# Reordering the two ends of a Fourier stage between two dense stages, on one core

## The chip, the core and the metric

The kernel runs on one core of one Trainium2 chip. TensorE (PE in the rows) does matrix products, VectorE (DVE), ScalarE (ACT) and GpSimd (POOL) do element-wise work, and SyncE (SP) issues every transfer. The metric is the time of one execution on the device in microseconds (us); lower is better. All arithmetic is fp32: each product is made of three matmuls of numbers that are split into a high and a low part (`_hi`, `_lo`).

## The reference

Three modules run one after the other on 8 batches of 576 tokens with 512 features. The third one is this (cut):

```python
def _moe2_ref(x, w_ch1, w_ch2):
    X = np.fft.fft(x, axis=1)
    X = np.fft.fft(X, axis=2)
    u = x + np.real(X)
    mu = np.mean(u, axis=-1, keepdims=True)
    var = np.mean((u - mu) ** 2, axis=-1, keepdims=True)
    un = (u - mu) / np.sqrt(var + 1e-06)
    ch = np.maximum(un @ w_ch1, 0.0) @ w_ch2
    return u + ch
```

Ahead of it stand an attention over 8 heads (softmax of q and k apart) and a gated MLP: relu(xk w_k) squared, times w_v, times a sigmoid gate.

## The kernel before, in words

There are three stages, each a queue per engine that is written out by hand; an engine takes its instructions in that order, and semaphores hold it back.

The **first stage** does attention and the gated MLP, batch by batch, each batch in two halves of 288 tokens. A half ends with `gated` (line 1185): `x2o` = product times gate. POOL then makes sums and differences of feature halves (`fold_features`, `x2f`, L1457 and L1458), and SP stores both to scratch tensors in DRAM (`store_x2`, L445 and L447).

The **Fourier stage** takes 8 batches. SP loads a batch of `x2f` (`x2fT`, L476) and of `x2` (`x2T`, L473), 1152 KB each. DVE and POOL fold the tokens (`fold_tokens` makes `ed`, L348; `fold_class` makes `fold` for four classes, L358); ACT takes the high part (`split_fold`, `g_hi`, L945), POOL the rest (`fold_lo`, `g_lo`, L1507). That is done one batch ahead. TensorE then does, for a batch, eight `features(i)` of 12 matmuls (`g` by `feat` into `y`) and six `tokens(q)` of 12 matmuls (`seq` by `y`), with six groups of four transposes of `x2T` (`turn_x2`, L747) in between. ACT and DVE copy each `y` out of PSUM (`y_hi` L1005, `y_lo` L1295); `features(i)` for i from 4 on waits for the `y_lo` that is four back plus one, and `tokens(1)` for all eight. DVE adds up the output (`mix`, `add_u`: `ds`, `ub`), SP stores it to `u_scratch` (L524).

The **last stage** is an MLP over 9 blocks of 512 rows of `u_scratch`: SP loads `un` (`load_un`, L528), DVE normalizes it (`norm(n, x)`, x from 0 to 4: two pairs of statistics, the aggregate, small steps on the reciprocal root with one step on ACT, the scaling L1344), TensorE transposes it (`turn`, L737), ACT and DVE split it (`unT_hi` L989, `unT_lo` L1350), and then 16 `up(f)` and 16 `down(f)` of 12 matmuls follow.

The weights of the last stage (16 chunks of `w_ch1`, 16 of `w_ch2`, 256 KB each) are loaded raw into stage buffers, split by ACT (L409) and by DVE or POOL (L418, `chunk_hi`, `chunk_lo`). Before the change all of `w_ch1` is split in the first and the last batch of the Fourier stage, and `w_ch2` from the last batch on; TensorE waits for all of `w_ch1` ahead of the first block (`chunks_ready(pe, W1_READY)`). The middle six batches are a hardware loop.

Of the kernel before, what the change touches and what calls it, by code (L numbers as in the profile page):

```python
# [24 lines left out]
P = 128  # L25
# [7 lines left out]
def build(nc, q, k, v, mu_k, mu_r, w_k, w_v, w_r, w_ch1, w_ch2, ident_in, dft_feat, dft_seq, x2_dram, x2f_dram, u_dram, out):  # L33
# [85 lines left out]
    w2a_hi = sb(root, "w2a_hi", [P, NA, D], F32R)  # L119
    wide = ExitStack()  # L120
    stage_wide = sb(wide, "stage_wide", [P, NA, CH])
    wide.close()
    w2a_lo = sb(root, "w2a_lo", [P, NA, D], F32R)
# [18 lines left out]
    NM = 8  # L142
    w2b_hi, w2b_lo = (sb(root, f"w2b_{x}", [P, NM, D], F32R) for x in ("hi", "lo"))
    un = sb(root, "un", [P, NJ, D])
    unT_hi, unT_lo = (sb(root, f"unT_{x}", [P, NC, BLK], F32R) for x in ("hi", "lo"))
    w2c_hi, w2c_lo = (sb(root, f"w2c_{x}", [P, NH - NA - NM, D], F32R) for x in ("hi", "lo"))
    h_hi, h_lo = (sb(root, f"h_{x}", [P, RING, BLK], F32R) for x in ("hi", "lo"))
# [22 lines left out]
    for c in range(NC):  # L170
        for n in range(0, F2, CH):
            chunks.append((w_ch1[c * P:(c + 1) * P, n:n + CH], w1_hi[:, c, n:n + CH], w1_lo[:, c, n:n + CH]))
    W1_READY = len(chunks)
# [4 lines left out]
    for f in range(NH):  # L178
        hi, lo = w2(f)
        chunks.append((w_ch2[f * P:(f + 1) * P, :], hi, lo))  # L180
    W2A_READY = W1_READY + NA
# [3 lines left out]

    SLOTS = 2 + NS
    WIDE = 2 + NA
    slot_of = [n if n < SLOTS else n % 2 for n in range(ALL_READY)]
    slot_of[SLOTS:K_READY] = [0, 1, 5, 6, 1]
    for i in range(W1_READY - DFT_READY):  # L190
        slot = (i - 10 if i >= 10 else i) % WIDE
        slot_of[DFT_READY + i] = slot if slot < 2 else SLOTS + slot - 2
# [7 lines left out]
    stage_in = [sem(f"stage_in{i}") for i in range(2 + NS + NA)]  # L200
# [99 lines left out]
    def chunk_cols(n):  # L300
        src, hi, lo = chunks[n]
        parts, cols = hi.shape[0], 1
        for x in hi.shape[1:]:
            cols *= x
        slot = slot_of[n]
        if slot < 2:
            raw = stage[0:parts, slot, 0:cols]
        elif slot < SLOTS:
            raw = stage_more[0:parts, slot - 2, 0:cols]
        else:  # L310
            raw = stage_wide[0:parts, slot - SLOTS, 0:cols]
# [4 lines left out]
    def chunk_pair(first, x):  # L316
        steps = (4, 6, 8, 9, 10) if first else (1, 3, 5, 8, 10)
        if x not in steps:
            return range(0)
        at = DFT_READY + (0 if first else 10) + 2 * steps.index(x)  # L320
        return range(at, at + 2)
# [84 lines left out]
    def chunk_hi(n):  # L406
        src, raw, hi, lo = chunk_cols(n)
        nc.scalar.wait_ge(stage_in[slot_of[n]], DMA * loads[n])
        nc.scalar.copy(hi, raw).then_inc(chunk_hi_done, 1)  # L409

    def chunk_lo(n, e=None):
# [3 lines left out]
        if W1_READY <= n < W1_READY + NA:  # L415
            e.wait_ge(chunk_lo_done[0], W1_READY // 2)
            e.wait_ge(chunk_lo_done[1], W1_READY // 2)
# [6 lines left out]
    def _(sp):  # L424
# [47 lines left out]
        def load_x2T(b):  # L472
            sp.dma_start(x2T[:], x2_dram[b]).then_inc(x2T_in, DMA)  # L473

        def load_x2fT(b):
            sp.dma_start(x2fT[:], x2f_dram[b]).then_inc(x2fT_in, DMA)  # L476

        def batch(b, load):
# [5 lines left out]
            if isinstance(b, int) and b == B - 1:  # L484
# [3 lines left out]
                for p in range(2):  # L488
                    sp.wait_ge(x2f_stored[p], DMA * 2)
# [27 lines left out]
        for c in range(NC):  # L517
            sp.wait_ge(x2_stored[c], DMA * 2 * B)
        for p in range(2):
            sp.wait_ge(x2f_stored[p], DMA * 2 * B)  # L520
# [9 lines left out]
        def fourier(b, first, last):  # L530
            if last:
                all_stored(sp, 1)
                sp.wait_ge(g_hi_done, CLS * B)
                sp.wait_ge(g_lo_done, CLS * B)
                load_un(0)
                for n in range(W1_READY, W1_READY + 2):
                    chunk_load(sp, n)
            if first:
                for n in range(DFT_READY + WIDE, DFT_READY + 10):
                    chunk_load(sp, n)  # L540
            if b < B - 2:
                sp.wait_ge(sum_done, b + 2)
                sp.wait_ge(diff_done2, b + 2)
                load_x2fT(b + 2)
            for q in range(NT):
                if last and q == 2:
                    for n in range(W1_READY + 2, W1_READY + NA):
                        chunk_load(sp, n)
# [4 lines left out]
            if first:  # L553
                for n in range(DFT_READY + 10, W1_READY):
                    chunk_load(sp, n)

        for b in range(B):
            fourier(b, b == 0, b == B - 1)
# [11 lines left out]
        sp.wait_ge(ds_ready, NT * B)  # L570
        load_ures(0)
        all_stored(sp, B)
        for n in range(W2A_READY, ALL_READY):
# [10 lines left out]
        mlp(0, True, False)  # L584
        with sp.Fori(1, NB - 1) as n:
            mlp(n, False, False)
        mlp(NB - 1, False, True)
# [6 lines left out]
    def _(pe):  # L594
# [136 lines left out]
        def turn(n, js):  # L731
            for j in js:
                after(pe, unT_free, NJ * n + (j - 1))
                if j == 0:
                    pe.wait_ge(un_ready, n + 1)
                for c in range(NC):
                    mm = pe.transpose(bank[6 + j % 2][:, c * P:(c + 1) * P], un[:, j, c * P:(c + 1) * P], ident[:])  # L737
                mm.then_inc(unT_full, 1)

        def fourier(b, last):  # L740
# [10 lines left out]
            def features(i):  # L751
# [4 lines left out]
                if i == 2 and isinstance(b, int) and b == 0:  # L756
# [42 lines left out]
        fourier(0, False)  # L799
        with pe.Fori(1, B - 1) as b:  # L800
            fourier(b, False)
        fourier(B - 1, True)

        def mlp(n, first, last):
            pe.wait_ge(unT_free, NJ * n + NJ)
            if first:
                pe.wait_ge(u_added, NT * B)
                chunks_ready(pe, W1_READY)

            def up(f):
                after(pe, h_free, NH * n + (f - 1))
                for kc in range(NC):
# [4 lines left out]
            def down(f):  # L818
                pe.wait_ge(h_free, NH * n + (f + 1))
                if first:  # L820
                    chunks_ready(pe, max(W2A_READY, W1_READY + f + 1))
# [30 lines left out]
    def _(act):  # L852
# [124 lines left out]
        act.wait_ge(x2_made, 8 * B)  # L977
# [6 lines left out]
        def turn_hi(n, js):  # L984
            for j in js:
# [3 lines left out]
                act.copy(unT_hi[:, :, j * P:(j + 1) * P], bank[6 + j % 2][:].rearrange("p (c n) -> p c n", c=NC)).then_inc(unT_hi_done, 1)  # L989

        def fourier(b, first, last):
# [5 lines left out]
            def w1_chunks(x):  # L997
                if first or last:
                    for n in chunk_pair(first, x):
                        chunk_hi(n)  # L1000

            for i in range(TILES):
# [3 lines left out]
                w1_chunks(i)  # L1006
            for q in range(NT):
# [595 lines left out]
```

## Time and profile before

| what | value |
|---|---|
| median of three runs (lowest, highest) | 1708.96 us (1707.31, 1709.76) |
| the profiled execution, its own time | 1709.41 us |
| its span, first to last instruction | 1707.6 us |
| TensorE busy | 1605.5 us, 94% of the span |
| VectorE, ScalarE, GpSimd busy | 794.5, 488.4, 342.3 us |
| mean granted TensorE clock | 0.976 of full speed (2.4 GHz) |

In a profile, an engine's busy time says little by itself; what counts is which engine's idle time stands on the chain that ends last, and what ended it. TensorE runs at one of two clocks, 1.2 or 2.4 GHz; the granted clock of a stretch is given as a share of the higher one, so 0.50 is the lower one throughout.

### The profile page before, as it was taken

The page shows a single profiled execution, that of the slowest core. Times are in us where ns is not written, and L with a number is a line of the kernel's source. Part 1 is how long each engine was busy: PE and PEld are TensorE (multiplying, and loading weights), DVE is VectorE, ACT ScalarE, POOL GpSimd, SP SyncE. Part 2 cuts the span into 40 slices and gives each one's busy share as a digit, 9 for nine tenths or more (in the row PEclk, how much of TensorE's full clock was granted, in tenths as well). Part 3 has the DMA queues.
Part 4 walks back from the last instruction along what each step waited for, and adds up shares of the span by engine and source line. Part 5 has one row for each costly group of instructions (what it writes and reads, how often), then busy time and mean ns, then how long its engine had stood idle before and what let it go on. Part 6 is the DMA issues. An engine that isn't in the chain of part 4 may idle for free.

```text
span 1707.6 us, 26149 instructions
## 1 busy us (share of the span) xinstructions
PE 1605.5 (94%) x9776; PEld 1439.8 (84%) x9776; DVE 794.5 (47%) x1353; ACT 488.4 (29%) x916; POOL 342.3 (20%) x213
## 2 busy tenths in 40 slices
PE   3799999999999999889979999999999999999998
PEld 3698989898989898889977888888888888888887
DVE  6867675758585845368872222222222213121211
ACT  3444444444444443334443111111111111111100
POOL 2242323323231314466631000000000000000000
PEclk8899999999999999879998999999999999999999
DMA  7432313140404002455643020202020202010100
GB/s 155 124 96 57 88 52 96 42 108 30 111 28 111 28 28 74 138 192 183 203 137 122 0 75 1 74 0 74 0 74 0 74 0 74 0 61 13 35 15 25
DMA packets 163921, 119.32 MB, mean 70 GB/s; under 512 B 119141, under 2 KB 136742, under 8 KB 161830
## 3 DMA queue, kind: packets, MB, share of 16 engines
q1 hardware_dynamic: 163878, 118.74, 23.7%
q8 instruction: 28, 0.46, 0.1%
q14 instruction: 15, 0.12, 0.0%
HBM read 80.96 MB, written 37.75 MB: 70 GB/s over the span
## 4 chain that ended last, share of the span: by engine, by line
PE 71%; DVE 12%; issue 6%; DMA 4%; ACT 4%; POOL 1%; SPq 1%; DVEq 0%; ACTq 0%; POOLq 0%
PE bank L296 22%; PE bank L297 22%; PE bank L298 22%; DMA x2T<-x_scratch 3%; DVE sq_lo L1204 2%; DVE sq L1210 2%; PE bank L644 2%; DVE kmix L1171 1%; PE bank L747 1%; ACT kn L861 1%; DVE qmax L1097 1%; PE bank L737 1%; DVE kvn L1091 1%; PE bank L633 1%; ACT relu L909 1%
## 5 line engine op out<-in xcount | busy, mean ns | idle before, releaser
L1407 DVE SCALAR_TENSOR_TENSOR h_lo<-bank,h_hi 128x512 fp32r<-128x512 f32 x144 | 99.6, 692 | 574.7 <-ACT h_hi L1031 574.7
L1031 ACT ACTIVATE h_hi<-bank 128x512 fp32r<-128x512 f32 x144 | 86.2, 598 | 660.6 <-PE bank L298 660.6
L296 PE MATMUL bank<-unT_hi,w_hi 128*128 128x512 f32 x576 | 224.8, 390 | 1.4 <-DVE unT_lo L1350 1.4
L298 PE MATMUL bank<-unT_hi,w_lo 128*128 128x512 f32 x576 | 224.6, 390 | 0.0
L297 PE MATMUL bank<-unT_lo,w_hi 128*128 128x512 f32 x576 | 224.5, 390 | 0.0
L296 PE MATMUL bank<-sq_hi,wv_hi 128*128 128x288 f32 x512 | 161.7, 316 | 27.1 <-DVE sq_lo L1204 25.5
L296 PE MATMUL bank<-xk_hi,wk_hi 128*128 128x288 f32 x512 | 158.7, 310 | 2.5 <-DVE sq L1210 1.4
L297 PE MATMUL bank<-xk_lo,wk_hi 128*128 128x288 f32 x512 | 153.2, 299 | 0.0
L298 PE MATMUL bank<-xk_hi,wk_lo 128*128 128x288 f32 x512 | 153.0, 299 | 0.0
L297 PE MATMUL bank<-sq_lo,wv_hi 128*128 128x288 f32 x512 | 152.3, 298 | 0.0
L298 PE MATMUL bank<-sq_hi,wv_lo 128*128 128x288 f32 x512 | 152.2, 297 | 0.0
L1210 DVE SCALAR_TENSOR_TENSOR sq<-bank,relu 128x288 f32<-128x288 f32 x128 | 58.0, 453 | 162.1 <-ACT relu L909 161.2
L296 PEld LDWEIGHTS bank<-sq_hi,wv_hi 128*128 128x128 f32 x512 | 97.0, 189 | 38.0 <-DVE sq_lo L1204 35.1
L296 PEld LDWEIGHTS bank<-unT_hi,w_hi 128*128 128x128 f32 x576 | 108.5, 188 | 24.3 <-DVE unT_lo L1350 1.8
L297 PEld LDWEIGHTS bank<-unT_lo,w_hi 128*128 128x128 f32 x576 | 108.5, 188 | 22.6
L298 PEld LDWEIGHTS bank<-unT_hi,w_lo 128*128 128x128 f32 x576 | 108.4, 188 | 22.5
L296 PE MATMUL bank<-w2b_hi,h_hi 128*128 128x512 f32 x288 | 112.0, 389 | 0.0
L297 PE MATMUL bank<-w2b_lo,h_hi 128*128 128x512 f32 x288 | 112.0, 389 | 0.0
L298 PE MATMUL bank<-w2b_hi,h_lo 128*128 128x512 f32 x288 | 112.0, 389 | 0.0
L901 ACT CAST sq_hi<-sq 128x288 fp32r<-128x288 f32 x128 | 55.4, 433 | 180.4 <-DVE sq L1210 180.4
L296 PEld LDWEIGHTS bank<-xk_hi,wk_hi 128*128 128x128 f32 x512 | 97.9, 191 | 5.3 <-DVE sq L1210 2.8
L1204 DVE TENSOR_TENSOR sq_lo<-sq,sq_hi 128x288 fp32r<-128x288 f32 x128 | 87.2, 681 | 30.7 <-ACT sq_hi L901 29.8
(165 smaller groups left out, 3608.2 us busy)
## 6 DMA issues: line engine op xcount, KB each, us to landing
kn<-in_k SPq DMA_DIRECT2D x64, 144.0 KB, 3.2
qn<-in_q SPq DMA_DIRECT2D x64, 144.0 KB, 3.3
vn<-in_v SPq DMA_DIRECT2D x64, 144.0 KB, 3.5
x_scratch<-x2o SPq DMA_DIRECT2D x64, 144.0 KB, 1.9
x2f_scratch<-x2f SPq DMA_DIRECT2D x32, 288.0 KB, 2.6
x2fT<-x2f_scratch SPq DMA_DIRECT2D x8, 1152.0 KB, 6.1
x2T<-x_scratch SPq DMA_DIRECT2D x8, 1152.0 KB, 7.5
u_scratch<-ub SPq DMA_DIRECT2D x48, 192.0 KB, 2.2
```

The lines of the kernel that those rows point to most:

```text
L296: nc.tensor.matmul(out_, l_hi, r_hi, start=first, stop=False)
L297: nc.tensor.matmul(out_, l_hi, r_lo, start=False, stop=False)
L298: return nc.tensor.matmul(out_, l_lo, r_hi, start=False, stop=last)
L633: mm = pe.transpose(misc(u)[:, c * TOK:(c + 1) * TOK], qn[:, t, 2 * c:2 * c + 2, :].rearrange("p h d -> p (h d)"), ident[0:TOK, 0:TOK])
L644: pe.matmul(misc(u)[:, 0:HALF], kvn[:, c], qT[:, c, h * HALF:(h + 1) * HALF], start=True, stop=True).then_inc(misc_full[u[0]], 1)
L737: mm = pe.transpose(bank[6 + j % 2][:, c * P:(c + 1) * P], un[:, j, c * P:(c + 1) * P], ident[:])
L747: mm = pe.transpose(x_bank(q)[0:TOK, c * P:(c + 1) * P], x2T[:, c, 2 * TOK * j + g:2 * TOK * (j + 1):2], ident[:])
L901: act.copy(sq_hi[:, f % RING], sq[:, f % 2]).then_inc(sq_hi_done, 1)
L1031: act.activation(h_hi[:, f % RING], bank[4 + f % 2][:], ACT.Relu).then_inc(h_hi_done, 1)
L1204: dve.tensor_tensor(sq_lo[:, f % RING], sq[:, f % 2], sq_hi[:, f % RING].bitcast(F32), ALU.subtract).then_inc(sq_lo_done, 1)
L1210: dve.scalar_tensor_tensor(out=sq[:, f % 2], in0=bank[4 + f % 2][:, 0:HALF], scalar=0.0, in1=relu1[:], op0=ALU.max, op1=ALU.mult).then_inc ...
L1407: dve.scalar_tensor_tensor(out=h_lo[:, f % RING], in0=bank[4 + f % 2][:], scalar=0.0, in1=h_hi[:, f % RING].bitcast(F32), op0=ALU.max, op1 ...
```

## The change

The Fourier stage's loop is written out, so that each batch can differ. At its start, POOL makes `g_lo` of batch 0 ahead of `fold_features` of the last half, SP issues the second `x2fT` load early and the first `x2T` load ahead of the last stores of `x2o` and `x2f`, and the wait for those stores moves from SP to DVE's first `add_u`. The `w_ch1` and `w_ch2` chunks leave the first and last batch: six of them are loaded and split in batches 1 to 6, one a batch, and 26 inside the first block of the last stage, two or three for each f (`mlp_chunks`), out of a new 12-slot buffer `late`; TensorE waits for each group of them where it is used. At its end, `load_un(0)` is written at the end of batch 6, `norm(0, x)` stands between the `y_lo` of batch 7, the first transposes of `un` stand ahead of `tokens(5)`, and all four use four different PSUM banks.

The core of the diff:

```diff
-    NM = 8
+    NM = 6
+    NL = 12
...
+    late = sb(wide, "late", [P, NL, CH])
...
+    add_w1(0)
+    add_w2(range(0, 2))
+    IN_FOURIER = len(chunks)
+    add_w1(1)
+    add_w2(range(2, 6))
+    add_w1(2)
+    add_w2(range(6, 10))
+    add_w1(3)
+    LATE_USED = len(chunks)
+    add_w2(range(10, NH))
     ALL_READY = len(chunks)
...
+    def mlp_chunks(f):
+        at = IN_FOURIER + (3 * f if f < 2 else 2 * f + 2)
+        return range(at, min(at + (3 if f < 2 else 2), ALL_READY))
+
+    def turn_bank(n, j):
+        return bank[(6, 7, 2, 3)[j] if isinstance(n, int) and n == 0 else 6 + j % 2]
...
 
         def load_x2T(b):
+            for c in range(NC):
+                sp.wait_ge(x2_stored[c], DMA * 2 * (b + 1))
             sp.dma_start(x2T[:], x2_dram[b]).then_inc(x2T_in, DMA)
...
         def load_x2fT(b):
+            for p in range(2):
+                sp.wait_ge(x2f_stored[p], DMA * 2 * (b + 1))
             sp.dma_start(x2fT[:], x2f_dram[b]).then_inc(x2fT_in, DMA)
...
         batch(B - 1, False)
-        wait_full(sp, last_use("gate1", 3))
-        wait_full(sp, last_use("gate1", 2))
-        for n in range(DFT_READY, DFT_READY + WIDE):
+        for n in range(DFT_READY, DFT_READY + 2):
             chunk_load(sp, n)
-        store_x2(B - 1, 1)
-
-
-        sp.wait_ge(sq_used, 2 * NF * B)
-        load_x2T(0)
         sp.wait_ge(sum_done, 1)
         sp.wait_ge(diff_done2, 1)
         load_x2fT(1)
-        for c in range(NC):
-            sp.wait_ge(x2_stored[c], DMA * 2 * B)
-        for p in range(2):
-            sp.wait_ge(x2f_stored[p], DMA * 2 * B)
+
+
+        sp.wait_ge(sq_used, 2 * NF * B)
+        sp.wait_ge(x2_made, 8 * B)
+        load_x2T(0)
+        store_x2(B - 1, 1)
...
+        def fourier(b, last):
             if b < B - 2:
                 sp.wait_ge(sum_done, b + 2)
                 sp.wait_ge(diff_done2, b + 2)
                 load_x2fT(b + 2)
+            if last:
+                sp.wait_ge(even_ready, 2 * B)
+                sp.wait_ge(odd_ready, 2 * B)
+                for n in range(IN_FOURIER + 2, IN_FOURIER + 6):
+                    chunk_load(sp, n)
             for q in range(NT):
-                if last and q == 2:
-                    for n in range(W1_READY + 2, W1_READY + NA):
-                        chunk_load(sp, n)
                 store_u(b, q)
+                if q == 1 and 1 <= b <= IN_FOURIER - DFT_READY:
+                    chunk_load(sp, DFT_READY + b + 1)
                 if not last and q == 3:
                     sp.wait_ge(x_full, NT * b + NT)
                     load_x2T(b + 1)
-            if first:
-                for n in range(DFT_READY + 10, W1_READY):
-                    chunk_load(sp, n)
+                if last and q == 4:
+                    sp.wait_ge(x_full, NT * B)
+                    for n in range(IN_FOURIER + 6, IN_FOURIER + 11):
+                        chunk_load(sp, n)
+            if b == B - 2:
+                all_stored(sp, 1)
+                sp.wait_ge(sum_done, B)
+                sp.wait_ge(diff_done2, B)
+                load_un(0)
 
         for b in range(B):
-            fourier(b, b == 0, b == B - 1)
+            fourier(b, b == B - 1)
...
+        for n in range(IN_FOURIER + 11, IN_FOURIER + 14):
             chunk_load(sp, n)
-
-        def mlp(n, first, last):
-            if not first:
-                store_out(n - 1)
-                load_ures(n)
+        sp.wait_ge(unT_full, NJ)
+        load_un(1)
+        for n in range(IN_FOURIER + 14, ALL_READY):
+            chunk_load(sp, n)
...
-                after(pe, unT_free, NJ * n + (j - 1))
+                if isinstance(n, int) and n == 0:
+                    pe.wait_ge(*((u_added, NT * (B - 1) + (j + 3)) if j < 2 else (ds_ready, NT * B - 1)))
+                else:
+                    after(pe, unT_free, NJ * n + (j - 1))
                 if j == 0:
                     pe.wait_ge(un_ready, n + 1)
...
-                if i >= TILES - 2:
+                if i >= TILES - 2 and b > 0:
                     turn_x2(i - (TILES - 2))
             for q in range(NT):
+                if last and q == NT - 1:
+                    turn(0, range(1))
                 tokens(q)
+                if q == 0 and b == 0:
+                    turn_x2(0)
+                    turn_x2(1)
                 if 1 <= q < NT - 1:
                     turn_x2(q + 1)
             if last:
-                pe.wait_ge(u_added, NT * b + JT + 1)
-                turn(0, range(NJ))
-
-        fourier(0, False)
-        with pe.Fori(1, B - 1) as b:
-            fourier(b, False)
-        fourier(B - 1, True)
+                turn(0, range(1, NJ))
+
+        for b in range(B):
+            fourier(b, b == B - 1)
...
+                if first and f < 2:
+                    pe.wait_ge(u_added, NT * B - (1 - f))
+                if first and f in w1_ready:
+                    chunks_ready(pe, w1_ready[f])
...
+                if i == 6 and 1 <= b <= IN_FOURIER - DFT_READY:
+                    chunk_hi(DFT_READY + b - 1)
+                if last and i == 3:
+                    roots(0)
             for q in range(NT):
+                if last and q == NT - 1:
+                    act.wait_ge(g_lo_done, CLS * B)
...
+            if b == 0 and q == 0:
+                for c in range(NC):
+                    dve.wait_ge(x2_stored[c], DMA * 2 * B)
+                for p in range(2):
+                    dve.wait_ge(x2f_stored[p], DMA * 2 * B)
...
+                if last and i < 3:
+                    if i == 2:
+                        dve.wait_ge(norm_step, 2)
+                    norm(0, i)
+                if last and i in (4, 5):
+                    norm(0, i - 1)
+                if i == 7 and 1 <= b <= IN_FOURIER - DFT_READY and b % 2 == 1:
+                    chunk_lo(DFT_READY + b - 1)
             for q in range(NT):
+                if last and q == NT - 1:
+                    dve.wait_ge(g_lo_done, CLS * B)
+                    dve.wait_ge(odd_ready, 2 * B)
+                    turn_lo(0, range(NJ))
                 mix(b, q)
                 add_u(b, q)
...
+        def fourier(b):
+            if b + 1 < B:
+                fold_tokens(pool, b + 1, 1)
+                for c in (2, 3):
+                    fold_class(pool, b + 1, c)
+            if 1 <= b <= IN_FOURIER - DFT_READY and b % 2 == 0:
+                chunk_lo(DFT_READY + b - 1)
+            if b + 1 < B:
+                for c in range(CLS):
...
-        fold_features(2 * B - 1)
         wait_full(pool, last_use("gate1", 3))
         for c in range(CLS):
             fold_lo(0, c)
+        fold_features(2 * B - 1)
...
+        for n in range(IN_FOURIER, ALL_READY):
```

What the queues look like, at three places. **POOL at the border of the first stage and the Fourier stage**, before (`x2f` is `fold_features` of the last half):

```order
L348 TENSOR_TENSOR ed<-x2fT 128x4x288 x2
L358 TENSOR_TENSOR fold<-ed 128x4x145
L358 TENSOR_TENSOR fold<-ed 128x4x144 x3
L1457 TENSOR_TENSOR x2f<-x2o 128x288
L1458 TENSOR_TENSOR x2f<-x2o 128x288
L1457 TENSOR_TENSOR x2f<-x2o 128x288
L1458 TENSOR_TENSOR x2f<-x2o 128x288
L1507 TENSOR_TENSOR g_lo<-fold,g_hi 128x4x145
L1507 TENSOR_TENSOR g_lo<-fold,g_hi 128x4x144 x3
L348 TENSOR_TENSOR ed<-x2fT 128x4x288
```

and with the change:

```order
L363 TENSOR_TENSOR ed<-x2fT 128x4x288 x2
L373 TENSOR_TENSOR fold<-ed 128x4x145
L373 TENSOR_TENSOR fold<-ed 128x4x144 x3
L1516 TENSOR_TENSOR g_lo<-fold,g_hi 128x4x145
L1516 TENSOR_TENSOR g_lo<-fold,g_hi 128x4x144 x3
L1466 TENSOR_TENSOR x2f<-x2o 128x288
L1467 TENSOR_TENSOR x2f<-x2o 128x288
L1466 TENSOR_TENSOR x2f<-x2o 128x288
L1467 TENSOR_TENSOR x2f<-x2o 128x288
L363 TENSOR_TENSOR ed<-x2fT 128x4x288
```

The four `g_lo` of batch 0 moved ahead of the four `x2f`. **SP's queue at the same border**, before:

```order
L404 DMA stage<-in_moe_w_ch 128x512 x2
L404 DMA stage_wide<-in_moe_w_ch 128x512 x4
L445 DMA x_scratch<-x2o 128x288 x2
L447 DMA x2f_scratch<-x2f 256x1x288
L445 DMA x_scratch<-x2o 128x288 x2
L447 DMA x2f_scratch<-x2f 256x1x288
L473 DMA x2T<-x_scratch 128x2304
L476 DMA x2fT<-x2f_scratch 128x2304
```

and with the change:

```order
L419 DMA stage<-in_moe_w_ch 128x512 x2
L496 DMA x2fT<-x2f_scratch 128x2304
L491 DMA x2T<-x_scratch 128x2304
L461 DMA x_scratch<-x2o 128x288 x2
L463 DMA x2f_scratch<-x2f 256x1x288
L461 DMA x_scratch<-x2o 128x288 x2
L463 DMA x2f_scratch<-x2f 256x1x288
L496 DMA x2fT<-x2f_scratch 128x2304
```

Both loads moved ahead of the stores. **DVE's queue in batch 7**, the last of the Fourier stage; before (`w_lo` is a chunk of `w_ch1`; `un` is first touched behind the second sum of the tokens part):

```order
L1295 TENSOR_TENSOR y_lo<-bank,y_hi 73x2x130
L1295 TENSOR_TENSOR y_lo<-bank,y_hi 72x2x130
L418 TENSOR_TENSOR w_lo<-stage,w_hi 128x512
L1295 TENSOR_TENSOR y_lo<-bank,y_hi 72x2x130 x2
L418 TENSOR_TENSOR w_lo<-stage_wide,w_hi 128x512
L1295 TENSOR_TENSOR y_lo<-bank,y_hi 72x2x130 x2
```

and with the change, from the last `ub` of batch 6 on:

```order
L1328 TENSOR_TENSOR ub<-bank,ds 96x255
L1306 TENSOR_TENSOR y_lo<-bank,y_hi 73x2x130
L1337 BN_STATS stats<-un 128x6 x2
L1306 TENSOR_TENSOR y_lo<-bank,y_hi 72x2x130
L1337 BN_STATS stats<-un 128x6 x2
L1306 TENSOR_TENSOR y_lo<-bank,y_hi 72x2x130
L1341 BN_AGGR mv<-stats 128x2 x4
L1344 TENSOR_SCALAR nrm<-mv 128x4
L1306 TENSOR_TENSOR y_lo<-bank,y_hi 72x2x130 x2
L1348 RECIPROCAL nrm<-nrm 128x4
```

The statistics of `un` moved from behind the sums of the tokens part into the `y_lo` steps, right behind the first of them; the chunks left. In SP's queue the load of `un` keeps its place, between the last store of batch 6 and the chunk loads of batch 7.

## Rows read from the trace of the kernel before

**Rows 1.** Stretches: us; busy PE, PEld, DVE, ACT, POOL; granted clock; DMA share; GB/s.
```profile
716.59:754.86 38.27, 27.26 (x192) 26.71 (x193) 21.71 (x38) 12.27 (x27) 34.16 (x22) 0.70 0.53 179
754.86:774.67 19.81, 19.81 (x193) 19.78 (x193) 14.20 (x35) 7.71 (x18) 8.59 (x7) 0.88 0.77 249
774.67:867.76 93.09, 89.40 (x963) 88.68 (x962) 75.00 (x177) 38.58 (x90) 59.21 (x35) 1.00 0.54 178
867.76:903.33 35.57, 23.68 (x211) 21.77 (x209) 25.57 (x65) 14.23 (x31) 6.75 (x5) 0.80 0.55 180
903.33:910.27 6.94, 6.94 (x25) 5.63 (x25) 1.29 (x2) 1.63 (x3) 0.64 (x1) 0.79 0.00 0
```
**Rows 2.** Waits of PE, whole program: total, times, longest us.
```profile
PE bank L296 <- DVE y_lo L1295: 6.7, 2, 4.1
...
PE bank L747 <- DMA x2T<-x_scratch: 4.4, 6, 0.9
PE bank L296 <- POOL g_lo L1507: 4.3, 1, 4.3
PE bank L296 <- DVE ds L1303: 4.3, 3, 3.1
```
**Rows 3.** Timeline of PE at the end of the Fourier stage.
```profile
897.47 1.94 PE L737 MATMUL bank<-ident,un 128*128 128x128 f32 x8 [4.96 <-DVE un L1344]
...
903.33 0.79 PE L296 MATMUL bank<-unT_hi,w_hi 128*128 128x512 f32 x1 [1.40 <-DVE unT_lo L1350]
```
**Rows 4.** Stretches of PE alone: us, busy, count, granted clock, DMA share.
```profile
720.92:725.30 4.38, 4.38 (x36) 0.50 1.04 365
738.68:754.86 16.18, 16.18 (x76) 0.51 0.55 172
754.86:759.50 4.64, 4.64 (x40) 0.50 0.92 311
784.11:793.06 8.95, 8.95 (x79) 1.00 0.34 93
```
**Rows 5.** Timeline of POOL at the stage border: start, us, operation, idle before.
```profile
716.37 0.79 POOL L1457 TENSOR_TENSOR x2f<-x2o 128x288 f32<-128x288 f32 x1 [19.95 <-DVE x2o L1185]
...
719.36 5.54 POOL L1507 TENSOR_TENSOR g_lo<-fold,g_hi 128x580 fp32r<-128x580 f32 x4
```
**Rows 6.** Timeline of ACT at the same place: the last g_hi.
```profile
713.10 0.67 ACT L945 CAST g_hi<-fold 128x576 fp32r<-128x576 f32 x1
```
**Rows 7.** Timeline of DVE, batch 0, batch 7 and the tail.
```profile
728.59 1.36 DVE L348 TENSOR_TENSOR ed<-x2fT 128x1152 f32<-128x1152 f32 x1 [3.63 <-DMA x2fT<-x2f_scratch]
...
869.82 0.75 DVE L1295 TENSOR_TENSOR y_lo<-bank,y_hi 73x260 fp32r<-73x260 f32 x2
...
887.57 1.28 DVE L1321 BATCH_NORM_STATS2 stats<-un 128x6 f32<-128x512 f32 x2
...
890.21 0.37 DVE L1325 BATCH_NORM_AGGREGATE mv<-stats 128x2 f32<-128x6 f32 x4
...
894.42 0.16 DVE L1332 RECIPROCAL nrm<-nrm 128x4 f32<-128x4 f32 x1
...
895.41 1.91 DVE L1344 TENSOR_SCALAR un<-un,mv,nrm 128x512 f32<-128x512 f32 x4
```
**Rows 8.** Timeline of SP, issues at the stage border and before batch 7's chunks.
```profile
720.26 0.62 SPq L473 DMA_DIRECT2D x2T<-x_scratch  x1
...
870.48 0.41 SPq L528 DMA_DIRECT2D un<-u_scratch  x1
```
**Rows 9.** Transfers between 866 and 880 us: count, KB, us to landing.
```profile
x2T<-x_scratch SPq DMA_DIRECT2D x1, 1152.0 KB, 7.4
un<-u_scratch SPq DMA_DIRECT2D x1, 1024.0 KB, 8.2
```
**Rows 10.** Timeline of SP inside the first block: chunk loads.
```profile
909.92 20.33 SPq L404 DMA_DIRECT2D stage<-in_moe_w_ch  x10
```
**Rows 11.** All nine loads of un: us to landing.
```profile
DMA to landing us min/median/max: 5.9/7.7/8.2
```

More of the change, by code:

```diff
@@ L118, in build @@
     NA = 4
[L119 to L123, printed above, removed]
+    w2a_hi, w2a_lo = (sb(root, f"w2a_{x}", [P, NA, D], F32R) for x in ("hi", "lo"))
     two = ExitStack()
@@ L199, in build @@
     filled = sem("filled")
-    stage_in = [sem(f"stage_in{i}") for i in range(2 + NS + NA)]
+    stage_in = [sem(f"stage_in{i}") for i in range(2 + NS + NL)]
     chunk_hi_done = sem("chunk_hi_done")
@@ L310, in chunk_cols @@
         else:
-            raw = stage_wide[0:parts, slot - SLOTS, 0:cols]
+            raw = late[0:parts, slot - SLOTS, 0:cols]
         if len(hi.shape) == 3:
@@ L1010, in fourier @@
                     split_fold(b + 1, q)
-                w1_chunks(TILES + q)
-                if last and q == 4:
-                    roots(0)
             if last:
-                turn_hi(0, range(NJ))
-        fourier(0, True, False)
-        with act.Fori(1, B - 1) as b:
-            fourier(b, False, False)
-        fourier(B - 1, False, True)
-        act.wait_ge(u_added, NT * B)
-        act.wait_ge(pq_full, NT * B)
-        all_stored(act, B)
+                turn_hi(0, range(1, NJ))
+        for b in range(B):
+            fourier(b, b == B - 1)
         def mlp(n, first, last):
@@ L1031, in mlp @@
                 act.activation(h_hi[:, f % RING], bank[4 + f % 2][:], ACT.Relu).then_inc(h_hi_done, 1)
-                if first and f < 6:
-                    for c in range(W2A_READY + 2 * f, W2A_READY + 2 * f + 2):
+                if first:
+                    for c in mlp_chunks(f):
                         chunk_hi(c)
@@ L1309, in add_u @@
             after(dve, u_stored[q % NU], DMA * u_uses(b, q))
+            if b == 0 and q == 0:
+                for c in range(NC):
+                    dve.wait_ge(x2_stored[c], DMA * 2 * B)
+                for p in range(2):
+                    dve.wait_ge(x2f_stored[p], DMA * 2 * B)
             x = x_bank(q)
@@ L1409, in mlp @@
                                          op1=ALU.subtract).then_inc(h_free, 1)
-                if first and f < 6:
-                    chunk_lo(W2A_READY + 2 * f + (W2A_READY % 2))
+                if first:
+                    for c in mlp_chunks(f):
+                        if c % 2 == 0:
+                            chunk_lo(c)
                 if not last:
@@ L1508, in fold_lo @@
                                ALU.subtract).then_inc(g_lo_done, 1)
-        def fourier(b, first, last):
-            def w1_chunks(x):
-                if first or last:
-                    for n in chunk_pair(first, x):
-                        if n % 2:
-                            chunk_lo(n)
-            for i in range(TILES):
-                if not last:
-                    if i == 1:
-                        fold_tokens(pool, b + 1, 1)
-                    if i in (3, 5):
-                        fold_class(pool, b + 1, i // 2 + 1)
-                w1_chunks(i)
-            for q in range(NT):
-                if not last and q < CLS:
-                    fold_lo(b + 1, q)
-                w1_chunks(TILES + q)
+        def fourier(b):
[7 more added lines that the diff above has]
+                for c in range(CLS):
+                    fold_lo(b + 1, c)
         pool.wait_ge(kmix_ready, 2 * B)
@@ L1539, in _ @@
             fold_lo(0, c)
+        fold_features(2 * B - 1)
         pool.wait_ge(sq_used, 2 * NF * B)
-        fourier(0, True, False)
-        with pool.Fori(1, B - 1) as b:
-            fourier(b, False, False)
-        fourier(B - 1, False, True)
-        pool.wait_ge(pq_full, NT * B)
-        pool.wait_ge(u_added, NT * B)
-        all_stored(pool, B)
-        for n in range(W2A_READY, ALL_READY):
+        for b in range(B):
+            fourier(b)
+        for n in range(IN_FOURIER, ALL_READY):
             if n % 2:
```

112 lines of the change are left out of this document (35 added, 77 removed).

## The prediction

> **What bounds the kernel now.** I read the slices of the page first: TensorE is busy 94% of the time, and its gaps and its lower clock stand at the two ends of the Fourier stage. So I cut the trace into stretches there [rows 1]. TensorE's last matmul of the first stage ends at 716.6. Batches 2 to 6 take 93.09 us together, 18.62 each, at full clock. Batch 0, with the gap ahead of it, takes 38.27; batch 1 takes 19.81; and batch 7, up to the first product of the last stage, takes 35.57. A batch's worth of work is in each of them, so nearly 40 us are lost at the two ends, in gaps and in clock. The waits of TensorE [rows 2] name the gaps: 4.3 us for `g_lo`, 6.7 for `y_lo` in two pieces, 4.3 for `ds`; 4.96 more for `un` stands in the timeline [rows 3]. The stretches at 0.50 [rows 4] name the clock: features of batch 0 run at half clock from 720.92 to 725.30, the tokens of batch 0 all of 738.68 to 754.86, and batch 1's features until 759.50. Tokens 1 to 5 take 16.18 us at half clock, and 8.95 in a middle batch at full.
>
> **The start.** `g_lo` of batch 0 started at 719.36 because POOL had sat 19.95 us waiting for `x2o` and then did `x2f` first, while the last `g_hi` was there at 713.8 [rows 5, 6]. With `g_lo` ahead of `x2f`, four pieces of 5.54/4 = 1.4 us follow the four `g_hi` and the last ends near 715.3, before TensorE needs the first. The 4.3 us gap goes, and TensorE goes from a busy stage straight into features, so the clock has no reason to fall. The gaps of `y_lo` came from DVE: it waited 3.63 us for the second `x2fT` [rows 7], which SP had queued behind the stores, and then shared time with chunks. Now that load is issued when the first fold is done, well ahead of the border, and batch 0 holds no chunk. What is late next is `x2T` of batch 0: its issue moves from 720.26 [rows 8] to about 717.2, and at 7.4 us to landing [rows 9] it is there at 724.6. TensorE wants it behind tokens(0), at 716.6 + 8 features of 0.8 (36 recorded matmuls take 4.38 us at half clock, so 12 take about 0.8 at full) + 1.5, that is 724.5: no gap, or a few tenths as in the middle batches, where the longest is 0.9 [rows 2]. So batch 0 becomes a middle batch, 38.27 - 18.62 = 19.65 us less, and batch 1, which starts at full clock, 19.81 - 18.62 = 1.19 less: **20.8 us** less. Bounds: 21.5, if `x2T` costs nothing; and 18, if DVE's first `add_u`, which now waits for stores queued behind the `x2T` load, holds tokens(3) back by up to 3 us.
>
> **The middle.** Each of batches 1 to 6 gets one load of 256 KB, one split on ACT and one subtraction on DVE or POOL. ACT is busy 38.58 of 93.09 us, POOL 59.21, DVE 75.00 [rows 1]; the subtraction is smaller than a piece of `g_lo` (1.4 us), and it stands where these engines wait for features. Left uncovered, six would cost 6 x 1.4 = 8 us; what may show is a later `x2T`, since the load goes ahead of it in SP's queue. I take **0.7 us more**, and 0 to 2.5 for the range. The written-out loop I cost at nothing: batch 7 was written out before as well. The 26 chunks in the first block are covered by TensorE's 5.44 us for each f (6.94 x 0.79 / 2 at full clock is 2.7 a product, two products for each f): ten chunk loads took 20.33 us, 2.03 each [rows 10], two or three for each f.
>
> **The end, where I look hardest.** The old tail loses time because `un` is normalized late. The change puts its statistics behind the first `y_lo` of batch 7. But the load of `un` keeps its place: it can go out only behind the last store of batch 6, which waits for the sum that DVE makes just before that `y_lo`. It was issued at 870.48 and took 8.2 us behind the `x2T` load [rows 8, 9], so it lands near 878.7. Call the start of batch 7 F (867.76): that is F + 10.9, and DVE now stands still from F + 2.5 until then with seven `y_lo` queued behind the wait. features(5) needs the second of them. TensorE runs out at F + 4.1 (five features of 0.8) and waits until DVE has done two statistics (1.28) and one `y_lo` (0.75/2): F + 12.6. **A new gap of 8.5 us** takes the place of the old ones, and the clock falls in it, as it did in the gap of 4.3 us.
>
> From the landing DVE needs two pairs of statistics (2.56), the aggregate and a small step (0.6), five small steps at 0.2 (1.0), the scaling (1.91), seven `y_lo` (2.7) and some 0.4 for ACT's root: 9.2 us, all from [rows 7]. So tokens(1), which needs all eight, starts at F + 20.1 instead of F + 9.4. Features 5 to 7 and the `x2T` transposes lie inside these 9 us even at half clock. Then come 8.95 us of tokens 1 to 5 [rows 4], 0.5 for the first transposes of `un` (half of 1.94 / 2 [rows 3], at full clock), and about 3.0 for the other three (1.5) and the copies behind the last of them (1.4, the old wait [rows 3]): the first product at F + 32.6 instead of F + 35.57, **2.9 us** earlier. At full clock, the first two products take 6.94 x 0.79 = 5.5 [rows 1]: **1.5** more. So the end gives 4.4 us; it gives 2.3 more if `un` lands in 5.9 us [rows 11], and 1.3 less if the four chunk loads issued right behind it share its time.
>
> **Sum** against the profiled execution (span 1707.6, own time 1709.41, which is 0.45 above the median of the runs): 1709.41 - 20.8 + 0.7 - 4.4 = 1684.9, and for the median 1684.5; I say 1685.
>
> **Rivals.**
> - *The clock stays low through the last tokens.* tokens(0) then ends late, tokens(1) starts at F + 21.5, tokens 1 to 5 take 16.18, the transposes double to 1.0 and 2.9, and the copies add 1.4: first product at F + 43.0, 7.4 us later than before. 1709.0 - 20.8 + 0.7 + 7.4 = **1696**. For it: tokens at half clock stay there. Against: more features come first than batch 1 needed.
> - *`un` is there in time.* Then batch 7 is a middle batch and the first product comes at F + 18.6 + 0.5 + 3.0 = F + 22.1, 13.5 earlier, and 1.5 for the clock: **1674**. Against it: the queue order and 8.2 us; for it, only a load that starts sooner than its store.
> - *Part of the start comes back.* The stores that DVE now waits for are queued behind 1152 KB of `x2T`; if that stalls tokens(3) long enough for the clock to fall, up to 3 us and then 7.2 us of slow tokens return: **1695**. Against: transfers that were issued together overlapped, and DVE has about 3 us in hand.
> - *Slower than before: weights in the first block come too late.* ACT waits in its queue for chunk n, and the next `h_hi` stands behind it. Twelve steps of f carry chunks; to lose the 24.5 us, each would have to take 2.04 us over 5.44, so a chunk 3.7 us. At 5 us a chunk: 12 x 4.6 = 55 more, **1739**. Against it: 2.03 us each, and nine of them are loaded before the block.
>
> **Chances.** The forecast 0.50; clock stays low 0.24; `un` in time 0.10; start partly back 0.10; nothing won in the end, for any of these at once, 0.03; weights late 0.03. The forecast's own range is 1680 to 1690 (end -6.7 to -3.1, start -21.5 to -18, middle 0 to 2.5). The range has to take in the low-clock case, and leaves out most of `un` in time: 1677 to 1698. A change of 0.2%, 3.4 us, is about what a measurement of this kernel can tell from none; faster by more than that 0.94, within it 0.03, slower 0.03.
>
> **What would show it.** In the new profile: no wait for `g_lo` and full clock in batch 0, batches 0 and 1 at 18.5 to 19.5 us; one wait of 7 to 10 us for `y_lo` in batch 7, DVE idle there until the `un` transfer lands; the wait for `un` ahead of the transposes gone; granted clock 1.00 or 0.50 in tokens 1 to 5 of batch 7. I am wrong if that wait is missing, or if batch 0 still shows half clock.

## The result and the profile after

The changed kernel takes **1698.48 us** (median of five, 1698.3 to 1699.92) beside 1708.99 for the kernel before on the same chip: a ratio of 0.9941, 95% interval 0.9928 to 0.9955. It is faster, as forecast, but by 10.5 us and not 24, and 1698.48 stands just above the range of 1677 to 1698. The profiled execution took 1699.29 us, its span is 1697.2 (1707.6 before).

The Fourier stage of the changed kernel, cut as in [rows 1] (us; PE busy, matmuls; granted clock; DMA share; GB/s): batch 0, batch 1, batches 2 to 6, batch 7 up to the first product; then the last stage.

```profile
715.71:734.69 18.98, 17.87 (x195) 1.00 0.71 230
734.69:753.15 18.46, 17.77 (x194) 1.00 0.64 209
753.15:844.36 91.21, 88.89 (x962) 1.00 0.61 197
844.36:876.48 32.12, 22.10 (x211) 0.84 0.49 159
876.48:1694.66 818.18, 815.95 (x3584) 1.00 0.11 39
```

Batch 0 runs at full clock in 18.98 us instead of 38.27 with its gap, and batch 7 begins 23.40 us earlier (844.36, before 867.76). Its first product starts at 876.48 instead of 903.33: 26.85 us earlier. PE's waits in the whole program, against [rows 2]:

```profile
PE bank L311 <- DVE y_lo L1306: 9.4, 2, 8.3
...
PE bank L764 <- DMA x2T<-x_scratch: 3.0, 5, 0.7
...
PE bank L311 <- DVE unT_lo L1366: 1.7, 1, 1.7
```

The waits for `g_lo`, `ds` and `un` are gone, and one of 8.3 us for `y_lo` has come. DVE's timeline names it: the statistics of `un` stand between the first `y_lo` and the second, and wait for the transfer.

```profile
846.43 0.41 DVE L1306 TENSOR_TENSOR y_lo<-bank,y_hi 73x260 fp32r<-73x260 f32 x1
855.07 1.29 DVE L1337 BATCH_NORM_STATS2 stats<-un 128x6 f32<-128x512 f32 x2 [8.23 <-DMA un<-u_scratch]
```

So far the time went where the prediction put it. But behind the first product, in the last stage, where no wait is, 16.4 of the 26.85 us are lost: from there to the start of the last matmul (at 1702.52 before, at 1692.04 now) it takes 815.56 us instead of 799.19. Here are the same 500 us of it, PE alone: first of the kernel before,

```profile
1000.00:1500.00 500.00, 500.00 (x2247) 1.00 0.10 35
```

then of the changed kernel:

```profile
1000.00:1500.00 500.00, 500.00 (x2199) 1.00 0.09 32
```

PE is busy all the time and at full clock in both, and does 2.2% fewer matmuls. The 3584 of the stage take 3584 x 500/2247 = 797.5 us at the first rate and 814.9 at the second: **17.4 us**. The busy share can't show this, since a slower matmul is a busy one too. The timeline can, in the starts. PE in the middle of a first product, before:

```profile
1202.00 0.39 PE L296 MATMUL bank<-unT_hi,w_hi 128*128 128x512 f32 x1
1202.23 0.39 PE L297 MATMUL bank<-unT_lo,w_hi 128*128 128x512 f32 x1
1202.46 0.39 PE L298 MATMUL bank<-unT_hi,w_lo 128*128 128x512 f32 x1
1202.68 0.39 PE L296 MATMUL bank<-unT_hi,w_hi 128*128 128x512 f32 x1
```

and in the changed kernel:

```profile
1202.31 0.40 PE L312 MATMUL bank<-unT_lo,w_hi 128*128 128x512 f32 x1
1202.55 0.39 PE L313 MATMUL bank<-unT_hi,w_lo 128*128 128x512 f32 x1
1202.78 0.40 PE L311 MATMUL bank<-unT_hi,w_hi 128*128 128x512 f32 x1
1203.01 0.39 PE L312 MATMUL bank<-unT_lo,w_hi 128*128 128x512 f32 x1
```

From 1000 us on, from one start to the next of the same product, the mean is 0.2267 us before and 0.2327 after (first products; the second products with `w2a` and `w2b` likewise, 0.2267 and 0.2328). The operations are the same, and so are the operands' tiles but for two slots of `w2b`, which are in `w2c` now; what has changed is where the tiles lie.

### The profile page after: what moved, and what is told of

Same layout as the page of the kernel before. It is cut to its first block, busy times and chain, and to the rows that moved or that the text cites. A ratio compares the mean times of both kernels' runs of the same rounds, so it can differ in the third digit from the quotient of the medians.

```text
span 1697.2 us, 25783 instructions
## 1 busy us (share of the span) xinstructions
PE 1607.4 (95%) x9776; PEld 1426.8 (84%) x9776; DVE 792.5 (47%) x1353; ACT 488.1 (29%) x916; POOL 343.0 (20%) x213
## 4 chain that ended last, share of the span: by engine, by line
PE 74%; DVE 12%; issue 5%; ACT 4%; DMA 3%; SPq 0%; POOL 0%; DVEq 0%; ACTq 0%
PE bank L311 23%; PE bank L313 23%; PE bank L312 23%; DMA x2T<-x_scratch 2%; DVE sq_lo L1215 2%; DVE sq L1221 2%; PE bank L658 2%; DVE kmix L1182 1%; ACT kn L881 1%; DVE qmax L1108 1%; PE bank L764 1%; DVE kvn L1102 1%; PE bank L647 1%; ACT relu L929 1%; PE bank L754 1%
## 5 line engine op out<-in xcount | busy, mean ns | idle before, releaser
L1455 POOL TENSOR_TENSOR xr_lo<-rmix,xr_hi 128x1152 fp32r<-128x1152 f32 x15 | 42.1, 2808 | 290.2 <-ACT xr_hi L895 290.2
L312 PEld LDWEIGHTS bank<-xk_lo,wk_hi 128*128 128x128 f32 x512 | 98.2, 192 | 0.7
L313 PEld LDWEIGHTS bank<-xk_hi,wk_lo 128*128 128x128 f32 x512 | 97.8, 191 | 0.0
```

The costliest lines, as they stand in the source:

```text
L312: nc.tensor.matmul(out_, l_hi, r_lo, start=False, stop=False)
L313: return nc.tensor.matmul(out_, l_lo, r_hi, start=False, stop=last)
L1455: pool.tensor_tensor(xr_lo[:, h], rmix[:, h], xr_hi[:, h].bitcast(F32), ALU.subtract).then_inc(xr_lo_done, 1)
```

## The experiments

**Theories.** The diff moves tiles: `seq_end` (2176 bytes a partition), `ub_end` (2240) and six slots of `w2b` instead of eight shift `un`, `unT`, `w2c` and `h`; `w1`, `w2a` and the head of `w2b` stay. *Placement*: the distance between starts follows where the two operands of a product lie. *Loop*: it follows from the written-out Fourier stage or from the new first block.

**lay_both**, the kernel before with two unused tiles:

```diff
+    pad_un = sb(root, "pad_un", [P, 544])
     un = sb(root, "un", [P, NJ, D])
...
+    pad_h = sb(root, "pad_h", [P, 560])
     h_hi, h_lo = (sb(root, f"h_{x}", ...
```

> The kernel before, with nothing changed but two unused tiles: 2176 bytes a partition ahead of un and 2240 ahead of h_hi. They put un, unT, w2c, h, ures and ob at the offsets within 4096 bytes that the changed kernel gives them. In the last stage the changed kernel's matmuls start 0.2327 us apart and those of before 0.2267, in every block. Placement theory: the distance follows the offsets of the tiles, so here it is 0.2327 as well, a block takes 90.8 us instead of 88.9, and the kernel is 9 x 2.0 = 17.7 us slower than before, 1726 to 1727 us. Loop theory: the distance comes from the Fourier stage being written out, or from the new first block; here both are as before, so 0.2267, and 1709 us.

Measured: 1728.76 us, 18.0 above the 1710.76 of the kernel before on that chip (ratio 1.0101, 1.0084 to 1.0118), and 0.2327 in both products. Two unused tiles alone bring back the whole loss.

**unroll**, all tiles where they were:

```diff
-        with pe.Fori(1, B - 1) as b:
+        for b in range(1, B - 1):
```

(and the same on ACT, DVE and POOL)

> The kernel before, with the loop over batches 1 to 6 of the Fourier stage written out on PE, ACT, DVE and POOL, all tiles where they were. Loop theory: matmuls of the last stage 0.2327 us apart, 17.7 us slower, 1726 us. Placement theory: 0.2267, and within 2 us of 1709; and the written-out loop by itself costs nothing in batches 1 to 6, as the prediction took it.

Measured: 1709.03 (0.9987, 0.9977 to 0.9996), 0.2267. The loop theory falls.

**lay_unT** (`pad_un` 2176 bytes, `pad_h` 6016; it moves `unT`, and `w2c` with it) and **lay_h** (`pad_h` 4416 alone) move one operand each:

> The kernel before, with two unused tiles: 2176 bytes a partition ahead of un, so that un, unT and w2c stand as far from a multiple of 8192 as in the changed kernel, and 6016 ahead of h_hi, so that h, ures and ob keep the offset within 8192 that they had before. Placement theory, with each product set by its own operands: the products that read unT (first product) go from 0.2267 to 0.2327, those that read h stay at 0.2267; 16 x 12 matmuls x 0.006 us x 9 blocks = 10.4 us slower than before, 1719 us. Placement theory, if it is one operand for both products: 1709 or 1726. Loop theory: 1709, 0.2267 everywhere.

> The kernel before, with one unused tile of 4416 bytes a partition ahead of h_hi: h, ures and ob move to the offset of the changed kernel, unT and w2 stay. Placement theory, each product by its own operands: first products stay at 0.2267, the products with h go to 0.2318; 16 x 12 x 0.005 x 9 = 8.6 us slower than before, 1717.5 us. If it is unT for both: 1709. Loop theory: 1709.

Measured: lay_unT 1723.38 (1.0075, 1.0056 to 1.0095), first products 0.2330, second ones 0.2281; lay_h 1721.94 (1.0071, 1.0053 to 1.0088), 0.2292 and 0.2336. Each product follows its own operands. The two add up to more than lay_both, in part because the products with `w2c` are slow in both (0.2329 and 0.2335, 0.2289 in lay_both), and in part because the matmuls right behind a slow group are disturbed too. In lay_h the twelve starts of a first product, whose operands didn't move, are on average 0.2308, 0.2308, 0.2358, 0.2283, 0.2325 and 0.2308 apart, and then 0.2267 for five more and 0.2258.

**Which distance counts.** all_128 moves everything together, the others move `unT`, `w2c` and `h` against `w1` and `w2a`; each is the kernel before with one or two unused tiles, as above (all_128: 128 bytes ahead of `w1_hi`; step_a: 512 ahead of `un` and 512 ahead of `h_hi`; step_b: 256 and 8064; off_256, off_128, off_64: that many bytes ahead of `un`).

> The kernel before with 128 unused bytes ahead of w1, which moves every tile of the last stage by the same 128 bytes. Relative theory (what counts is how the stationary and the moving operand lie to each other): spacing 0.2267, 1709 us. Absolute theory (what counts is where each stands; unT of the changed kernel stands on a multiple of 512 and that of before does not, w1 now does): spacing 0.229 to 0.237, up to 1727 us.

> The kernel before with 512 unused bytes ahead of un and 512 more ahead of h_hi: unT stands 512 bytes off its old distance to w1 (modulo 8192), h 1024 off its distance to w2a. In the changed kernel these are 2176 and 4416, that is 128 and 320 modulo 512. If a distance of 0 modulo 512 is what makes 0.2267: 0.2267 in both products, 1709. If it is 0 modulo 1024: 0.23 for unT and w1, 0.2267 for w2a and h, 1719. If it is 0 modulo 2048 or more: 0.23 in both, 1727.

> The kernel before with unT 256 bytes off its old distance to w1, and h 128 off its distance to w2a (256 unused bytes ahead of un, 8064 ahead of h_hi). Steps of 256 suffice: 0.2267 for unT and w1, about 0.233 for w2a and h. Steps of 128 suffice for h: 0.2267 there, though unT, moved by 2176 = 17 x 128, went to 0.233. Neither: 0.23 or more in both, 1727 us.

> The kernel before with 256 unused bytes ahead of un, so that unT, w2c and h all stand 256 bytes off their old distance to w1 and w2a. If a distance of 0 modulo 256 is enough: 0.2267 in both products, 1709. If it has to be 0 modulo 512: 0.229 to 0.233 in both, 1719 to 1727.

> The same with 128 bytes. The changed kernel's unT is 128 off modulo 512 and runs at 0.2327; distance theory: 0.233 in the first product, and as much with h: 1727. If the changed kernel's loss came of the 64 bytes that h is off modulo 128: 0.2267 in the first product, 1709 to 1712.

> The same with 64 bytes, a quarter of the step that step_b left open. Distance theory: slow in both products, 0.229 to 0.236, 1719 to 1735 us. If only steps of 128 matter and less is within one line: 0.2267, 1709.

Measured, with the shifts that the run gives the tiles (bytes of a partition, modulo 256), the mean distance of starts (second products: those with `w2a` and `w2b`) and the matmuls in the same 500 us:

| run | unT to w1 | h to w2a | first product, us | second, us | in 500 us | time, us |
|---|---|---|---|---|---|---|
| before | 0 | 0 | 0.2267 | 0.2267 | 2247 | 1709 to 1711 |
| changed kernel | 128 | 64 | 0.2327 | 0.2328 | 2199 | 1698.48 |
| lay_both | 128 | 64 | 0.2327 | 0.2327 | 2198 | 1728.76 |
| lay_unT | 128 | 0 | 0.2330 | 0.2281 | 2209 | 1723.38 |
| lay_h | 0 | 64 | 0.2292 | 0.2336 | 2208 | 1721.94 |
| all_128 | 0 | 0 | 0.2267 | 0.2267 | 2249 | 1709.40 |
| step_a | 0 | 0 | 0.2267 | 0.2267 | 2248 | 1712.68 |
| step_b | 0 | 128 | 0.2293 | 0.2330 | 2207 | 1725.95 |
| off_256 | 0 | 0 | 0.2267 | 0.2267 | 2248 | 1707.74 |
| off_128 | 128 | 128 | 0.2333 | 0.2334 | 2193 | 1731.73 |
| off_64 | 64 | 64 | 0.2313 | 0.2334 | 2203 | 1723.14 |

(the last six are single executions). all_128 says that the place of one tile doesn't matter: modulo 512, `w1` stood there where `unT` stands in the changed kernel. What counts is the distance of the two operands: at a multiple of 256 bytes both products run at 0.2267, at 64 or 128 more they do not. The products with `w2c`, which the table leaves out, bear this out and add something: they start 0.2277 apart before, 0.2272 and 0.2295 in off_64 and off_128, where `w2c` and `h` move together, and 0.2326 to 0.2335 in lay_h, lay_unT and step_b, where `h` lies 64 or 128 more than a multiple of 256 behind `w2c`. In the changed kernel and in lay_both it lies 2240 behind, 192 more than a multiple, and they start 0.2288 and 0.2289 apart: so not every distance off the multiple costs as much. step_b's first product, 256 off, is slow only behind the second products (its last matmuls but one are 0.2267 apart again), as in lay_h. Why 256, and whether it is TensorE's loading of weights that meets its own reading of the other operand, no run here tells.

**after_lay**, the changed kernel with those distances mended:

```diff
+    unT_at = sb(root, "unT_at", [P, 480])
     unT_hi, unT_lo = (sb(root, f"unT_{x}", ...
...
-    ub_end = sb(root, "ub_end", [P, 560])
+    ub_end = sb(root, "ub_end", [P, 1024])
...
-                for n in range(IN_FOURIER + 2, IN_FOURIER + 6):
+                for n in range(IN_FOURIER + 2, IN_FOURIER + 5):
```

(the later chunks likewise up to + 10 and + 14, so that no chunk is loaded over `x2T` or `ub` too early)

> The changed kernel with unT, w2c and h moved so that each again stands a multiple of 4096 bytes from w1 and w2a, as before (1920 unused bytes ahead of unT, 4096 instead of 2240 ahead of h); the buffers of the late chunks move along, so three chunks instead of four go out at the start of batch 7. Nothing else differs. Placement theory: matmuls of the last stage are back at 0.2267 us and it gives 17.7 us: 1698.5 - 17.7 = 1681. If the offsets within 4096 are not what counts, but how the tiles lie to each other in some other way: 1698. Rival, that the first block of the change has a cost of its own that the spacing hides: between, 1685 to 1690.

Measured: **1681.26** (1680.94 to 1682.27; ratio 0.9835, 0.9821 to 0.9848), 0.2267, 2256 matmuls in the 500 us. Its first product starts at 876.34 (876.48 in the changed kernel), so the whole gain lies in the last stage. That is 3.7 us below the prediction's sum of 1685.

**start_undo**, after_lay with POOL's order at the border as before:

```diff
+        fold_features(2 * B - 1)
         wait_full(pool, last_use("gate1", 3))
         for c in range(CLS):
             fold_lo(0, c)
-        fold_features(2 * B - 1)
```

> The changed kernel with the tiles placed as in the run after_lay, and POOL's order at the start of the Fourier stage as before: x2f first, then g_lo of batch 0. Order theory of the prediction: TensorE waits 4.3 us for g_lo again and the clock falls in that gap; if tokens then stay at half clock as before, up to 16 us come back (4.3 of gap, 2.2 in features, 7.2 in tokens 1 to 5, 2.3 in batch 1's features): 1692 to 1697 against 1681 for after_lay. If the clock comes back within the features: 1687. Rival, that the gap was not this order's: 1681, batch 0 at 19 us.

Measured: 1686.32 (0.9858, 0.984 to 0.9876). The wait is back to the tenth:

```profile
PE bank L312 <- POOL g_lo L1517: 4.3, 1, 4.3
```

and the clock falls in it, but features bring it back (the stretch at half clock, then batch 0 as a whole):

```profile
720.27:726.21 5.94, 5.94 (x49) 0.50 0.86 276
...
720.27:740.59 20.32, 20.32 (x193) 0.85 0.56 180
```

So the order of `g_lo` is worth some 5 us (5.1 between the two medians, which are of two chips; 4.6 between the starts of the first product in the traces, 880.94 and 876.34). Its gap alone does not leave the tokens of batch 0 at half clock, as they were before [rows 4]. The gaps of `y_lo` that stood behind it in the kernel before are absent here; there the clock was back at 725.3 as well, and fell again behind the one of 4.1 us that ended at 738.7. That these gaps made it fall is likely by their place and was not tried by itself.

**after_un**, the changed kernel with `un` loaded ahead of the stores of batch 6, and **after_both**, the same on top of after_lay:

```diff
+            if b == B - 2:
+                all_stored(sp, 1)
+                sp.wait_ge(sum_done, B)
+                sp.wait_ge(diff_done2, B)
+                load_un(0)
             for q in range(NT):
                 store_u(b, q)
...
-            if b == B - 2:
-                ...
-                load_un(0)
```

> The changed kernel with the load of un issued at the head of batch 6's stores instead of behind them; it needs only rows of batch 0, and its tile is free once the fold of batch 7 is summed, at about 831 us, so it should land before DVE wants it at 846.8. Order theory (the 8.3 us wait for y_lo in batch 7 comes from the place of this load in SP's queue): the wait is gone, the clock stays at 1.00, and the first product starts 22.1 us behind the start of batch 7 instead of 32.1: 1698.5 - 10 = 1688.5, with the matmuls still 0.2327 apart. Rival: the load then delays x2T or the stores, or the statistics hold DVE up by themselves (6.1 us of them in one batch); 3 to 6 us of the 10 come back, 1692 to 1695.

> The changed kernel with both: the placement of the tiles and the early load of un. If the two causes are separate the gains add up: 1698.5 - 17.7 - 10 = 1671. If the clock or the loads tie them together: 1675 to 1681.

Measured: 1693.82 (0.99, 0.9885 to 0.9915) and 1677.15 (0.9804, 0.9782 to 0.9825), 4 to 5 us better and not 10, and scattered: the five executions of after_both took 1672.67 to 1682.28 at a mean granted clock of 0.993 to 0.984. The 8.3 us wait is gone. In its place stand two small ones, here in after_both: 0.62 us for a `y_lo` inside the features of batch 7, and 0.92 for the last `y_lo`, behind tokens(0):

```profile
851.01 0.25 PE L312 MATMUL bank<-feat_hi,g_hi 128*72 128x130 f32 x1 [0.62 <-DVE y_lo L1307]
...
856.08 0.36 PE L312 MATMUL bank<-y_hi,seq_hi 73*96 73x258 f32 x1 [0.92 <-DVE y_lo L1307]
```

and then the clock falls, and is back only 13.65 us later, inside tokens(5):

```profile
857.69:871.34 13.65, 13.65 (x66) 0.50 0.24 68
871.34:875.00 3.66, 1.94 (x17) 1.00 0.85 267
```

That is the prediction's first rival, behind a gap of about a microsecond and not of eight. By the mean granted clock it does not come in every execution: the two fastest of after_both have 0.993, as high as any of after_pool below.

**after_pool**, after_both with the scaling of `un` moved off DVE:

```diff
-                if last and i in (4, 5):
-                    norm(0, i - 1)
+                if last and i == 4:
+                    norm(0, 3)
...
+        pool.wait_ge(rstd_ready, 1)
+        for j in range(NJ):
+            ins = pool.tensor_scalar(un[:, j], un[:, j], mv[:, j, 0:1], nrm[:, 2, j:j + 1], ALU.subtract, ALU.mult)
+        ins.then_inc(un_ready, 1)
```

> The kernel of the run after_both with the scaling of un of the first block (1.90 us on DVE ahead of the last two y_lo of batch 7) moved to POOL, which has nothing to do there. In after_both the clock fell at 857.7, at the border from features to tokens of batch 7, behind waits of 1.5 us for y_lo and 1.4 for x2T. Theory: without the scaling y_lo is in time, the clock stays, and the median is that of after_both's runs of highest clock, 1672.7, with less spread than 1672.7 to 1682.3. Rival, that the waits for x2T are enough to drop the clock: 1675 to 1682 again.

Measured: **1672.31** (1669.97 to 1674.2; ratio 0.978, 0.9767 to 0.9794), the fastest of all. Batch 7 up to the first product, and the scaling on POOL:

```profile
843.03:865.28 22.25, 19.91 (x210) 1.00 0.52 165
```

```profile
851.00 8.25 POOL L1547 TENSOR_SCALAR un<-un,mv,nrm 128x512 f32<-128x512 f32 x4 [9.07 <-DVE nrm L1357]
```

Four scalings take 8.25 us there instead of 1.90 on DVE, but nothing waits for POOL, the wait of 0.92 is gone (that of 0.61 ahead of it stays), the clock stays at 1.00, and the first product comes 22.25 us behind the start of the batch, where the prediction's rival with `un` in time had 22.1.

## Why the prediction was right, and where it failed

- **The start** was right in its mechanism, and 3.3 us larger than forecast, which is beyond its bounds. Forecast 20.8 less 0.7 for the middle: batch 7 starts 23.4 us earlier. The features start 5.2 earlier (forecast 4.3); 0.7 of that is luck, since the first stage's last matmul starts at 715.58 here and at 716.29 before, a place that scatters from 713.2 to 718.2 over the runs. Batch 0 takes 18.98 (18.62), batch 1 18.46. Most of the 3.3 is in the middle: batches 2 to 6 take 91.21 instead of 93.09, where a loss of 0.7 was charged; the waits for `x2T` fell from 4.4 to 3.0, so the added loads were hidden; what else made the middle shorter is not shown. That start_undo loses 5.1 us shows about what `g_lo` is worth; the shares of the earlier `x2fT` and of the moved chunks were not taken apart.
- **The new gap** was right: 8.3 us (8.5), with `un` landing at F + 10.7 (10.9) after 8.0 us (8.2), and the first product at F + 32.1 (32.6, which is 3.0 earlier than before, where the prediction has 2.9). after_un shows that SP's order makes the gap. But taking it out is worth the 9 us between the medians of after_lay and after_pool only once DVE's own queue is cleared too.
- **The clock** was right for this kernel, and less safe than it looked: the half clock ends before the tokens,

```profile
851.51:861.75 10.24, 5.02 (x37) 0.50 0.44 165
```

  but in after_both the tokens ran at half clock. The Trainium skill (TensorE: Matmul & The Clock Gate, Part 1) says that activity releases the throttle. The trace of after_both agrees that it is released in the end, at 871.34, with tokens still running, but 66 matmuls of tokens and transposes had by then run back to back for 13.65 us at half clock.
- **The step that failed** is the sum itself. Apart from 1.5 us of clock in the first two products, it took the last stage as unchanged and gave it no term at all, though the diff moves `unT`, `w2c` and `h` and so the operands of 3456 matmuls. Worked with what was measured: 1684.9 - 3.3 (start) - 0.5 (end) + 17.9 (the 16.4 of the last stage, and the 1.5 of half clock that were to be saved in it) = 1699.0, and the profiled execution took 1699.29. lay_both shows that the placement alone costs that much, 18.0 us, and after_lay that it can be had back, 17.2 us between the medians. No row of before priced this, since all of its tiles of the last stage stand a multiple of 8192 bytes apart; it could have been named as an unknown with 3456 places to act on.
- None of the four rivals was the case: `un` was late, the clock came back, nothing of the start was lost, no weight was late. That the median lies between the forecast and no change has a cause that none of them held.

## What to carry to other kernels

When a change moves tiles, list the matmuls whose operands move against each other, and compare their distance from start to start in the trace: a busy TensorE at full clock can still be 2 to 3% slower. Here a distance of a multiple of 256 bytes a partition between the two operands was the fast one, and unused bytes ahead of a tile were enough to get it. A wait that is removed is worth its length only if no small one stands behind it: here the clock fell behind one of 0.9 us in the profiled execution of after_both, and the first product came 29.67 us behind the start of batch 7, where after_pool, without that wait, has 22.25.

## What the runs showed of the hardware that was not expected

- Matmuls of 128 x 128 by 128 x 512 start 0.2267 us apart when their operands are a multiple of 256 bytes apart, and 0.231 to 0.234 on average at 64 or 128 bytes more (`unT` and `w1`, `h` and `w2a` or `w2b`), most single distances being 0.224 to 0.241; behind a slow group up to eight of the next are disturbed as well (the products with `w2c` in off_128). At 192 bytes more (`h` and `w2c` in the changed kernel) it was 0.2288, beside 0.2277 for these products before. The Trainium skill (SBUF — State Buffer, SBUF: two separate sides) says that TensorE's port waits for no other engine; these runs don't gainsay it, since it is two operands of TensorE itself that count.
- Features brought the clock back within 5.94 us (start_undo) and within 10.24 us with an idle stretch in it (the changed kernel); tokens and transposes had run for 13.65 us without a gap when it came back (after_both).
